# Routing's end in a gated feed-forward kernel: bank copies, rank products, small operations and the expert loop's turn

## The diff under test

- A semaphore counts each of the banks 0 to 2 as it is completed in a group's last unit, and each bank's copy waits for its own count.
- The rank products take float32r operands, with a zero slot at each end of the one-hot and its running sum, so that two matmuls over all 40 columns replace four float32 ones. The triangle and the ones are copied into float32r once.
- Choosing an expert fuses two VectorE operations, and placing rows has one operation fewer in its chain; another, `outside`, moves ahead.
- The first dummy store and the step iota move from the expert phase's start on GpSimd into the rational phase's start.
- The expert loop takes eight tiles a turn, so four turns instead of eight.

```diff
         def evacuate(n, par):
             rows_free(act, n, par)
-            act.wait_ge(g_used, unit_of(n, NF - 1) + 1 + RG)
             for t in ACT_TS:
+                wait_sums(act, n, t)
                 nc.scalar.mul(rows[:, par, t, :], pA[t][:, 0:W], -1.0).then_inc(rows_act, 1)
...
+        def wait_sums(eng, n, t):
+            if t < TT - 1:
+                eng.wait_ge(sums_ready, n * (TT - 1) + t + 1)
+            else:
+                eng.wait_ge(g_used, unit_of(n, NF - 1) + 1 + RG)
...
+                    if f == NF - 1 and t < TT - 1:
+                        last.then_inc(sums_ready, 1)
...
-                link(V.tensor_scalar(pick[:, :, :], diff[:, :, :], 0.0, -float(NE), ALU.is_ge, ALU.mult))
-                link(V.tensor_tensor(pick[:, :, :], pick[:, :, :],
-                                     expert[:, :].unsqueeze(1).broadcast_to([P, TT, NE]), ALU.add))
+                link(V.scalar_tensor_tensor(pick[:, :, :], diff[:, :, :], 0.0,
+                                            expert[:, :].unsqueeze(1).broadcast_to([P, TT, NE]), ALU.is_ge, ALU.mult))
...
-                link(V.tensor_copy(upto[:, 0, :], onehot[:, 0, :]))
-                for t in range(1, TT):
-                    ins = V.tensor_tensor(upto[:, t, :], upto[:, t - 1, :], onehot[:, t, :], ALU.add)
+                for t in range(TT):
+                    ins = V.tensor_tensor(upto[:, t + 1, :], upto[:, t, :].bitcast(f32), chosen[:, t, :], ALU.add)
...
-                link(V.tensor_tensor(base[:, :], base[:, :], pX[:, TT * NE:(TT + 1) * NE], ALU.add))
-                ins = V.tensor_tensor(place[:, :, :], place[:, :, :], onehot[:, :, :], ALU.mult)
-                ins.then_inc(rank_used, 1)
+                V.tensor_tensor(base[:, :], base[:, :], pX[:, TT * NE:(TT + 1) * NE], ALU.add).then_inc(rank_used, 1)
+                link(V.tensor_tensor(place[:, :, :], place[:, :, :], chosen, ALU.mult))
                 dve.wait_ge(rank_used, n + 2)
                 link(V.tensor_reduce(where[:, :], place[:, :, :], AXIS_X, ALU.add))
-                link(V.scalar_tensor_tensor(where[:, :], active[:, :], -float(2 * NE * REGION), where[:, :], ALU.mult, ALU.add))
-                V.tensor_scalar(slot[:, par, :], where[:, :], float(2 * NE * REGION), None, ALU.add).then_inc(slot_ready, 1)
+                V.tensor_tensor(slot[:, par, :], where[:, :], outside[:, :], ALU.add).then_inc(slot_ready, 1)
...
+            ahead["wait_stored"](dve)
+            dve.wait_ge(ones_ready, 5)
+            V.tensor_copy(before_r[:, :], before[:, :])
+            V.tensor_copy(ones_r[:, :], ones[:, :])
+            V.tensor_copy(onehot[:, TT, :], blank[:, :])
+            link(V.tensor_copy(upto[:, 0, :], blank[:, :]))
...
-                T.matmul(rank[:, 0, :], before[:, :], onehot[:, 0, :], start=True, stop=True)
-                T.matmul(rank[:, 1:TT, :], before[:, :], onehot[:, 1:TT, :], start=True, stop=False)
-                T.matmul(rank[:, 1:TT, :], ones[:, :], upto[:, 0:TT - 1, :], start=False, stop=True)
-                last = T.matmul(rank[:, TT, :], ones[:, :], upto[:, TT - 1, :], start=True, stop=True)
-                last.then_inc(rank_ready, 1)
+                T.matmul(rank, before_r[:, :], onehot[:, :, :].rearrange("p t e -> p (t e)"), start=True, stop=False)
+                T.matmul(rank, ones_r[:, :], upto[:, :, :].rearrange("p t e -> p (t e)"),
+                         start=False, stop=True).then_inc(rank_ready, 1)
...
-            with eng.Fori(0, STEPS // RING) as ii:
-                with eng.If(ii * RING < turns):
-                    for u in range(RING):
-                        one(ii, u, ii * RING + u)
+            with eng.Fori(0, STEPS // TURN) as ii:
+                with eng.If(ii * TURN < turns):
+                    for u in range(TURN):
+                        one(ii, u, ii * TURN + u)
...
-            pool.dma_start(first_result[0:1, :], table[0:1, 3, 0:1]).then_inc(res_stored, 16)
-            plan["prepare"](pool)
```

More of the change, by code:

```diff
@@ L1273, in _rational_phase @@
         first_scatter = nc.dram_tensor("first_scatter", [2, 1], u32).ap()
+        first_result = nc.dram_tensor("first_result", [1, 1], u32).ap()
+        blank = sb("blank", [P, NE])
         before = sb("before", [P, P])
@@ L1291, in _rational_phase @@
         first = sb("first", [P, TT])
-        onehot = sb("onehot", [P, TT, NE])
-        upto = sb("onehot_upto", [P, TT, NE])
+        onehot = sb("onehot", [P, TT + 1, NE], f32r)
+        chosen = onehot[:, 0:TT, :].bitcast(f32)
+        upto = sb("onehot_upto", [P, TT + 1, NE], f32r)
+        before_r = sb("before_r", [P, P], f32r)
+        ones_r = sb("ones_r", [P, P], f32r)
         total = sb("total", [P, TT])
@@ L1296, in _rational_phase @@
         where = sb("where", [P, TT])
+        outside = sb("outside", [P, TT])
         slot = sb("slot", [P, 2, TT], u32)
@@ L1319, in _rational_phase @@
         g_used = sem("g_used")
+        sums_ready = sem("sums_ready")
         diff_ready = sem("diff_ready")
@@ L1407, in _ @@
         def _(pool):
-            nc.gpsimd.iota(expert[:, :], pattern=[[1, NE]], base=0, channel_multiplier=0,
+            nc.gpsimd.iota(expert[:, :], pattern=[[1, NE]], base=-NE, channel_multiplier=0,
                            allow_small_or_imprecise_dtypes=True)
@@ L1414, in _ @@
             nc.gpsimd.memset(ones[:, :], 1.0).then_inc(ones_ready, 1)
-            pool.wait_ge(ones_ready, 2)
+            nc.gpsimd.memset(blank[:, :], 0.0).then_inc(ones_ready, 1)
+            pool.wait_ge(ones_ready, 3)
             nc.gpsimd.affine_select(out=before[:, :], in_=before[:, :], compare_op=ALU.is_gt, fill=0.0,
-                                    base=0, pattern=[[1, P]], channel_multiplier=-1).then_inc(ones_ready, 1)
+                                    base=0, pattern=[[1, P]], channel_multiplier=-1).then_inc(ones_ready, 2)
             ahead["wait_stored"](pool)
@@ L1463, in _ @@
                 pool.dma_start(first_scatter[n:n + 1, :], token[0:1, 0:1]).then_inc(scattered[n], 16)
+            pool.dma_start(first_result[0:1, :], token[0:1, 0:1]).then_inc(routing["res_stored"], 16)
             pool.sem_inc(g_split, RG)
@@ L1599, in evacuate @@
                 rows_free(dve, n, par)
-                dve.wait_ge(g_used, unit_of(n, NF - 1) + 1 + RG)
                 for t in DVE_TS:
+                    wait_sums(dve, n, t)
                     V.tensor_scalar(rows[:, par, t, :], pA[t][:, 0:W], -1.0, None, ALU.mult).then_inc(rows_dve, 1)
@@ L1621, in choose_first @@
                 dve.wait_ge(diff_ready, n + 1)
-                link(V.tensor_scalar(pick[:, :, :], diff[:, :, :], 0.0, -float(NE), ALU.is_ge, ALU.mult))
-                link(V.tensor_tensor(pick[:, :, :], pick[:, :, :],
-                                     expert[:, :].unsqueeze(1).broadcast_to([P, TT, NE]), ALU.add))
+                link(V.scalar_tensor_tensor(pick[:, :, :], diff[:, :, :], 0.0,
+                                            expert[:, :].unsqueeze(1).broadcast_to([P, TT, NE]), ALU.is_ge, ALU.mult))
                 link(V.tensor_reduce(first[:, :], pick[:, :, :], AXIS_X, ALU.min))
-                link(V.tensor_tensor(onehot[:, :, :], pick[:, :, :], first[:, :].unsqueeze(2).broadcast_to([P, TT, NE]),
+                link(V.tensor_tensor(pick[:, :, :], pick[:, :, :], first[:, :].unsqueeze(2).broadcast_to([P, TT, NE]),
                                      ALU.is_equal))
-                link(V.tensor_tensor(onehot[:, :, :], onehot[:, :, :], active[:, :].unsqueeze(2).broadcast_to([P, TT, NE]),
+                link(V.tensor_tensor(onehot[:, 0:TT, :], pick[:, :, :], active[:, :].unsqueeze(2).broadcast_to([P, TT, NE]),
                                      ALU.mult))
-                link(V.tensor_copy(upto[:, 0, :], onehot[:, 0, :]))
-                for t in range(1, TT):
-                    ins = V.tensor_tensor(upto[:, t, :], upto[:, t - 1, :], onehot[:, t, :], ALU.add)
+                for t in range(TT):
+                    ins = V.tensor_tensor(upto[:, t + 1, :], upto[:, t, :].bitcast(f32), chosen[:, t, :], ALU.add)
                     if t < TT - 1:
@@ L1642, in settle @@
                 dve.wait_ge(token_ready, 1)
+                V.tensor_scalar(outside[:, :], active[:, :], -float(2 * NE * REGION), float(2 * NE * REGION), ALU.mult, ALU.add)
                 link(V.reciprocal(rows[:, par, :, DM:DM + 1], total[:, :].unsqueeze(2)))
@@ L1695, in ranks @@
                 pe.wait_ge(onehot_ready, n + 1)
-                pe.wait_ge(ones_ready, 3)
                 pe.wait_ge(rank_used, n + 1)
-                rank = pX[:, 0:(TT + 1) * NE].rearrange("p (t e) -> p t e", t=TT + 1)
-                T.matmul(rank[:, 0, :], before[:, :], onehot[:, 0, :], start=True, stop=True)
-                T.matmul(rank[:, 1:TT, :], before[:, :], onehot[:, 1:TT, :], start=True, stop=False)
-                T.matmul(rank[:, 1:TT, :], ones[:, :], upto[:, 0:TT - 1, :], start=False, stop=True)
```

(32 more changed lines are left out.)

## The program it belongs to

```python
h = x @ w_in
P = a[0] + a[1] * h + a[2] * h2 + a[3] * h3
Q = 1.0 + np.abs(b[0]) * np.abs(h) + np.abs(b[1]) * h2
x = (P / (Q + 1e-06)) @ w_out
...
do_compute = x @ w_skip > 0
out = x.copy()
if not do_compute.any():
    return out
xc = x[do_compute]
logits = xc @ w_gate
e_idx = np.argmax(logits, axis=1)
gate_w = softmax(logits)[e_idx]
for e in range(8):
    y[e_idx == e] = gate_w * (np.maximum(xc @ w1[e], 0.0) @ w2[e])
out[do_compute] = xc + y
```

## Baseline

| | before |
|---|---|
| median of 3 runs | 887.76 us |
| the profiled execution's own time | 884.22 us |
| its span | 882.4 us |
| TensorE busy | 672.7 us (76%) |
| VectorE busy | 705.1 us (80%) |
| ScalarE busy | 552.9 us (63%) |
| GpSimd busy | 319.4 us (36%) |

### Its profile

How to read it: one execution, slowest core, us unless ns; L and a number is a source line. 1 busy time by engine, 2 the same in 40 slices (tenths; PEclk the granted TensorE clock), 3 DMA queues, 4 the chain that set the end, 5 groups by cost and what they waited for, 6 DMA issues and landing times. The chain is left out here.

```text
span 882.4 us, 11988 instructions
## 1 busy us (share of the span) xinstructions
PE 672.7 (76%) x4130; PEld 606.4 (69%) x4131; DVE 705.1 (80%) x999; ACT 552.9 (63%) x860; POOL 319.4 (36%) x312
## 2 busy tenths in 40 slices
PE   0027358775857595697899999999999999999960
PEld 0017358664856594696699889889788888888850
DVE  3999997899899978564778798888788878888750
ACT  5151455365536334664889878978787987987830
POOL 0000006100720000001566557657556755765722
PEclk9999975868877898698999999999999999999995
DMA  8230410341005112452001100010100100010002
GB/s 267 107 144 1 161 54 10 134 108 71 19 19 126 55 27 58 167 198 74 1 1 36 37 1 12 26 37 1 37 36 0 36 36 0 0 36 2 0 36 77
DMA packets 50543, 49.58 MB, mean 56 GB/s; under 512 B 29744, under 2 KB 45104, under 8 KB 47920
## 3 DMA queue, kind: packets, MB, share of 16 engines
q1 hardware_dynamic: 38288, 43.28, 14.7%
q10 hardware_dynamic: 10560, 5.52, 2.2%
q0 software_dynamic: 1632, 0.01, 0.1%
HBM read 37.77 MB, written 15.79 MB: 61 GB/s over the span
## 5 line engine op out<-in xcount | busy, mean ns | idle before, releaser
L1442 POOL TENSOR_TENSOR quad<-quad,hsq 128x512 f32<-128x512 f32 x96 | 126.7, 1320 | 90.0 <-ACT hsq L1487 89.7
L1434 POOL TENSOR_TENSOR g_lo<-g,g_hi 128x512 fp32r<-128x512 f32 x96 | 124.5, 1297 | 70.1 <-ACT g_hi L1512 69.9
L1728 PE MATMUL pA<-w_out_hi,g_hi 128*128 128x394 f32 x384 | 132.8, 346 | 6.8 <-DVE rows L1602 4.6
L1730 PE MATMUL pA<-w_out_hi,g_lo 128*128 128x394 f32 x384 | 131.4, 342 | 0.0
L1729 PE MATMUL pA<-w_out_lo,g_hi 128*128 128x394 f32 x384 | 131.3, 342 | 0.0
L1582 DVE SCALAR_TENSOR_TENSOR num<-g,coef,pR 128x512 f32<-128x512 f32 x96 | 71.8, 748 | 73.5 <-ACT pR L1506 68.8
L1712 PE MATMUL pH<-xT_hi,w_in_hi 128*128 128x512 f32 x288 | 117.4, 408 | 8.1 <-DVE g L1592 4.8
L1714 PE MATMUL pH<-xT_hi,w_in_lo 128*128 128x512 f32 x288 | 116.2, 403 | 0.0
L1713 PE MATMUL pH<-xT_lo,w_in_hi 128*128 128x512 f32 x288 | 115.9, 403 | 0.0
L1486 ACT ACTIVATE quad<-pH,coef 128x512 f32<-128x512 f32 x96 | 65.3, 680 | 34.8 <-PE pH L1714 34.7
L1023 PE MATMUL pT<-ident,tilde 128*96 128x128 f32 x192 | 37.9, 364 | 59.9 <-DVE tilde L829 26.8
(11 more groups left out here) (189 smaller groups left out, 1545.2 us busy)
## 6 DMA issues: line engine op xcount, KB each, us to landing
qin<-in_q_dram SPq DMA_DIRECT2D x4, 1152.0 KB, 7.9
vt<-in_v_dram SPq DMA_DIRECT2D x24, 192.0 KB, 3.8
kin<-in_k_dram SPq DMA_DIRECT2D x4, 1152.0 KB, 5.1
x_cols<-xout ACTq DMA_DIRECT2D x48, 96.0 KB, 2.1
xT<-x_cols SPq DMA_DIRECT2D x6, 768.0 KB, 4.3
out_dram<-rows SPq DMA_DIRECT2D x6, 768.0 KB, 3.6
are<-in_a_re_dram SPq DMA_DIRECT2D x3, 1152.0 KB, 5.1
aim<-in_a_im_dram SPq DMA_DIRECT2D x3, 1152.0 KB, 7.6
```

The costliest lines, as they stand in the source:

```text
L1434: nc.gpsimd.tensor_tensor(g_lo[:, f % RG, :], g[:, f % RG, :], g_hi[:, f % RG, :].bitcast(f32), ALU.subtract).then_inc(g_split, 1)
L1442: nc.gpsimd.tensor_tensor(quad[:, t, :], quad[:, t, :], hsq[:, t, :], ALU.add).then_inc(quad_ready, 1)
L1728: T.matmul(pA[t][:, 0:W], g_hi[:, f % RG, ts], w_out_hi[:, f, :], start=(f == 0), stop=False)
L1730: last = T.matmul(pA[t][:, 0:W], g_lo[:, f % RG, ts], w_out_hi[:, f, :], start=False, stop=(f == NF - 1))
```

## A guess before measuring

The prediction took TensorE's own order of work to bound the group loop, and one chain the end. Savings of 7 us in the loop, 2.4 in the end's routing and 3.3 behind it made 12.7 off 887.8: 875 us, range 866 to 883.

## Timing with the edit

| | before | after |
|---|---|---|
| median of 4 runs each | 886.82 us | 874.20 us |
| lowest, highest | 882.88, 887.98 us | 874.02, 876.47 us |
| the profiled execution's own time | 884.22 us | 874.02 us |
| its span | 882.4 us | 872.3 us |

The 10.1 us can be cut at the same events of both traces. A group is measured from the start of one group's rank products on TensorE to the next's.

What follows compares the result with a forecast made beforehand.

Steps and rivals of the forecast that it cites:

- Inside the group loop: In the token-group loop, at five group boundaries: savings of 8.5 us, of which 7 us were expected to arrive.
- the first one: In the group loop: TensorE, busy 74.50 of 76 us, sets the pace; small operations taken from VectorE alone save nothing.
- Bank copies: At five group boundaries: copying each bank when complete removes nearly all of TensorE's 4.6 us wait, about 4 us.
- Rank products: In the group loop: two passes instead of eight save 0.7 us five times, 3.5 us.
- VectorE's small operations: At five group boundaries: one chain operation fewer takes about 0.2 us a time from TensorE's one-hot wait, 1 us.
- The routing at the end: Last group's routing, one chain: earlier copies 0.5 us, products 1.3 us, shorter VectorE chain 0.6 us; 2.4 us saved.
- Behind the tile count: Expert phase, where all tiles are skipped: GpSimd's moved work and fewer turns together save 3.3 us.
- GpSimd's store and iotas: At the expert phase's start: moving them away saves 0.8 us.
- The turns: In the expert loop: eight skipped turns become four, with half of the last 10.0 us put on them; 2.5 us saved.
- The rival: Expert loop: skipping a doubled body costs more than fewer turns save; part of a 891 us case, chance of slower 0.05.

## Afterwards

### Why the time was right and half of the reasons were not

Forecast were 875 us, 12.7 us off the kernel before; measured were 874.2, 12.6 off between the medians. Between the profiled executions the gain is 10.1 us; it came from three places, and the largest part of the forecast had the wrong cause.

**The main cause.** About 6 of the 10.1 us lie behind the last matmul of the group loop, where nothing overlaps: 3.7 us in the expert loop's skipped turns and what surrounds them, 2.3 us in the last group's routing. With the loop set back to four tiles a turn, the changed kernel took 877.93 us instead of 874.20, 3.7 us more, and VectorE's turns 9.1 us instead of 5.3. Four turns fewer, at 0.76 us each, are 3.0 us of it. The rest is the first turn, 3.0 us against 4.1 in the kernel before and 3.7 with four tiles put back, and it does not go with the number of turns: in four other kernels with eight tiles a turn the first took 3.8 to 4.1 us.

**Inside the group loop: 7 us forecast, 3.9 measured, and none of it from a shorter order of work on TensorE.** The terms added up to 8.5 us, of which 7 were expected to arrive. The step that failed is the first one: from a busy share of 98% it was concluded that TensorE's own order of work sets the pace, and that small operations taken from VectorE alone would not count. At the group boundary, where the change acts, it was the other way about.
- *Bank copies, 4 us forecast: 0.* The wait of TensorE for the copies was 4.6 us before and 5.2 after. With all copies waiting for the last bank again, a group still took 71.03 us, and the kernel 875.08. VectorE reaches the copies some three microseconds after the last bank is complete, since its own unit comes first in its order. A wait names the engine that came last, not the event that held that engine up.
- *Rank products, 3.5 us forecast: 0.* The products themselves did shrink as forecast, by 0.7 us a group: from their start to the next second product it took 0.91 us before and 0.24 after. With the four products put back a group took 71.02 us, as with two: TensorE had only come earlier to its next wait for VectorE. The first unit behind the two products began 2.70 us after their start, against 3.17 us with four; by the fourth unit it was 15.92 against 15.94, and the lead was gone.
- *VectorE's small operations, 1 us forecast through the one-hot wait: 1.4 us.* That is the 0.3 us that an undisturbed group lost. Of it 0.2 us a group is the forecast term itself: TensorE's five waits for the one-hot sums fell from 2.9 to 2.0 us. With the old operations put back they were 3.0 us, the group took 71.32 us again, and the kernel 877.32. In the units in which VectorE also routes, TensorE waits for VectorE.
- *The loop's return, not forecast: 2.5 us.* Where the loop over groups jumps back, VectorE paused 2.0 and 1.3 us for nothing but its own issue before; after, ScalarE paused once, 1.7 us. The kernel before with only the expert loop's turn changed had the same two pauses of VectorE and 74.06 us for that group, so they, and 1.7 of the 2.5 us, go with the code; the other 0.8 us goes with the granted clock, which fell there only in the profile of the kernel before. In the five kernels built on the changed one the third group took 71.1 to 72.8 us, and in one of them, with the common wait for the banks put back, no engine paused there. The Trainium skill says, in "Runtime: NRT & Kernel Launch", under "Instruction fetch mechanics", that a taken branch out of the fetched window makes the sequencer wait for a fetch. VectorE's first pause and ScalarE's stand where that rule puts them, at the first operation behind the jump; VectorE's second stands one operation later, and the page gives no price. That the layout of the code decides which engine pauses was only argued, as no run moved code alone.

**The routing at the end: 2.4 us forecast, 2.3 measured.** Copies 0.6, one-hot chain 0.2, products 1.2, placing 0.3. Here the reading was sound in the main, because one operation follows the other. But only 0.7 of the 1.2 us is the number of products: with the four put back alone the stretch from the last matmul to the tile count took 6.85 us instead of 6.15. The four took 1.48 us there and 1.98 in the kernel before, where the granted clock was 0.50 throughout; so the other 0.5 us came from reaching the products earlier, with the clock still at 1.00 when they began, which was not forecast. The 1.2 us could not have been more: VectorE's other operations between them now end later than the products do.

**Behind the tile count: 3.3 us forecast, 3.7 measured.** GpSimd's store and iotas, 0.8 us of it, were not on the path: from the tile count to VectorE's first turn it took 11.6 us with them and 11.6 without, and before, GpSimd left its turns at 877.1, VectorE at 881.8. No run put them back alone. The turns were worth more than the 2.5 us put on them: VectorE's went from 9.4 to 5.3 us, of which 3.0 us for four turns fewer and 1.1 for the shorter first turn; 0.4 us were lost again behind its last one. A skipped turn costs VectorE 0.76 us, and the first 3 to 4 us. The rival, that a longer body costs more to skip, fell: with sixteen tiles a turn the second turn took 0.8 us.

**The total.** The loop gave 3.1 us less than forecast, the end 0.3 us more. The medians still agree because the kernel before scatters, 882.9 to 888.0 us, and its median lies 2.6 us above the execution that was profiled. In two later rounds of thirteen executions each its median was 885.62 and 884.23 us, 11.4 and 10.0 us above 874.20. So the forecast took off too much from a start that was too high, and the agreement within 1 us is in part chance.

### What to carry to other kernels

A high busy share of one engine does not say that every microsecond taken from its order of work is gained: look whether the next thing it meets is a wait for another engine, above all in the few units where that engine has extra work. Before a semaphore inside a loop is made finer, look when the waiting engine gets to that wait; if it comes microseconds after the event, nothing is there to gain. Loops that do nothing still have a price, by the turn, and the first one and each return of a loop can cost microseconds that belong to no instruction.

### What the hardware showed that was not expected

A turn of the expert loop in which every tile is skipped cost 0.76 to 0.8 us on VectorE for bodies of four, eight and sixteen tiles, the first turn 3.0 to 4.1 us. VectorE's small operations at the end, on 4 to 32 elements a partition, start 0.18 to 0.23 us after one another where each waits for the one ahead; with no wait between them the second starts after 0.08 us. The base update and the product behind it show both: 0.20 us apart before, with a wait (858.61 and 858.81), 0.08 after, without (852.53 and 852.61). The Trainium skill, "VectorE: DVE Perf Modes", "The DRAIN you can't avoid", reports for a series of eight copies that a semaphore behind each costs nothing extra, and says that an operation that is not held starts earlier. For operations as small as these the trace agrees with the second and differs from the first, by 0.12 us each.
